# A plain first block of 512 tokens in a Strassen MLP, with its weight units made in the ring

**Profiler page.** The page is one execution under the profiler, slowest core; times in us unless marked ns, Lnnn a source line. Parts: engine busy times, 40 slices in busy tenths (PEclk is TensorE's granted clock), DMA queues, the critical chain, the costliest instruction groups (busy, mean ns, idle before and its releaser), DMA issues.

```text
span 1626.1 us, 26501 instructions
## 1 busy us (share of the span) xinstructions
PE 1544.0 (95%) x9696; PEld 1392.5 (86%) x9696; DVE 920.7 (57%) x1659; ACT 612.1 (38%) x1140; POOL 488.7 (30%) x303
## 2 busy tenths in 40 slices
PE   5799999999999999999877899999999999999998
PEld 4799999999999999999866688888888888888797
DVE  6656464646465544688758743494249523842363
ACT  4555555554545454344343242213222322222122
POOL 3435151425252425666437412121003100300010
PEclk9999999999999999999978999999999999999999
DMA  8441414232323121577568985664357435742594
GB/s 191 116 117 33 115 44 101 58 87 69 84 81 73 41 80 67 186 243 247 205 207 276 323 299 193 240 210 166 104 201 237 147 102 184 244 143 94 174 362 135
DMA packets 203070, 255.19 MB, mean 157 GB/s; under 512 B 123173, under 2 KB 144870, under 8 KB 200934
## 3 DMA queue, kind: packets, MB, share of 16 engines
q1 hardware_dynamic: 201926, 254.02, 49.4%
q10 hardware_dynamic: 1056, 0.00, 0.0%
HBM read 193.16 MB, written 60.82 MB: 156 GB/s over the span
## 4 chain that ended last, share of the span: by engine, by line
PE 76%; DMA 8%; DVE 6%; POOL 4%; issue 3%; ACT 2%; SPq 2%; DVEq 0%; ACTq 0%; POOLq 0%
PE bank L321 23%; PE bank L323 23%; PE bank L322 23%; DMA x2T<-x_scratch 3%; PE bank L853 2%; DMA w_scratch<-h_split 2%; PE bank L880 1%; POOL xk_lo L1911 1%; DMA ring<-w_scratch 1%; POOL xr_lo L1906 1%; PE bank L866 1%; PE bank L1012 1%; PE bank L1002 1%; DVE qmax L1488 1%; DVE kmix L1434 1%
## 5 line engine op out<-in xcount | busy, mean ns | idle before, releaser
L321 PE MATMUL bank<-uf,ring 128*128 128x512 f32 (+1 forms) x560 | 216.0, 386 | 21.1 <-DMA ring<-w_scratch 17.9
L321 PE MATMUL bank<-ring,h_split 128*128 128x512 f32 x576 | 224.4, 390 | 0.0
L323 PE MATMUL bank<-ring,h_split 128*128 128x512 f32 x576 | 224.1, 389 | 0.0
L322 PE MATMUL bank<-ring,h_split 128*128 128x512 f32 x576 | 224.1, 389 | 0.0
L322 PE MATMUL bank<-uf,ring 128*128 128x512 f32 (+1 forms) x560 | 211.1, 377 | 0.0
L323 PE MATMUL bank<-uf,ring 128*128 128x512 f32 (+1 forms) x560 | 210.7, 376 | 0.0
L2018 POOL TENSOR_TENSOR unT<-unT 128x1024 f32<-128x1024 f32 (+1 forms) x20 | 44.6, 2241 | 413.7 <-DVE uf L1803 348.6
L321 PE MATMUL bank<-sq_hi,wv_hi 128*128 128x288 f32 x512 | 161.7, 316 | 5.8 <-DVE sq_lo L1614 5.8
L321 PE MATMUL bank<-xk_hi,wk_hi 128*128 128x288 f32 x512 | 158.8, 310 | 7.7 <-DVE sq_lo L1614 6.0
L1619 DVE SCALAR_TENSOR_TENSOR bank<-bank,relu 128x288 f32<-128x288 f32 x128 | 59.1, 461 | 168.9 <-ACT relu L1208 168.7
L323 PE MATMUL bank<-xk_hi,wk_lo 128*128 128x288 f32 x512 | 152.3, 297 | 0.0
(11 more groups left out here) (188 smaller groups left out, 3656.5 us busy)
## 6 DMA issues: line engine op xcount, KB each, us to landing
ring<-w_scratch SPq DMA_DIRECT2D x214, 512.0 KB, 4.3
w_scratch<-h_split SPq DMA_DIRECT2D x22, 512.0 KB, 6.0
kn<-in_k SPq DMA_DIRECT2D x64, 144.0 KB, 3.3
vn<-in_v SPq DMA_DIRECT2D x64, 144.0 KB, 3.7
x_scratch<-x2o SPq DMA_DIRECT2D x64, 144.0 KB, 2.0
x2f_scratch<-x2f SPq DMA_DIRECT2D x32, 288.0 KB, 2.6
x2fT<-x2f_scratch SPq DMA_DIRECT2D x8, 1152.0 KB, 7.8
x2T<-x_scratch SPq DMA_DIRECT2D x8, 1152.0 KB, 7.6
```

Source lines behind the costliest of these rows:

```text
L321: nc.tensor.matmul(out_, l_hi, r_hi, start=first, stop=False)
L322: nc.tensor.matmul(out_, l_hi, r_lo, start=False, stop=False)
L323: return nc.tensor.matmul(out_, l_lo, r_hi, start=False, stop=last)
```

**Starting point.**

| | before |
|---|---|
| median of three runs | 1623.41 us |
| the profiled execution's own time | 1627.91 us |
| its span | 1626.1 us |
| PE busy | 1544.0 us (95%) |
| DVE / ACT / POOL busy | 920.7 / 612.1 / 488.7 us |
| DMA moved | 255.19 MB |
| DMA issues ring<-w_scratch | 214, of 512 KB each |
| share of PE in the chain that ended last | 76% |
| share of DMA in that chain | 8% (x2T<-x_scratch 3%, w_scratch<-h_split 2%, ring<-w_scratch 1%) |

**Task.**

```python
def _moe2_ref(x, w_ch1, w_ch2):            # x: what linear attention and a gated MLP gave
    X = np.fft.fft(x, axis=1)
    X = np.fft.fft(X, axis=2)
    u = x + np.real(X).astype(np.float32)
    mu = np.mean(u, axis=-1, keepdims=True)
    var = np.mean((u - mu) ** 2, axis=-1, keepdims=True)
    un = (u - mu) / np.sqrt(var + 1e-06)
    ch = np.maximum(un @ w_ch1, 0.0) @ w_ch2      # w_ch1: 512 x 2048, w_ch2: 2048 x 512
    return (u + ch).astype(np.float32)
```

**Modification.** The odd group of 512 tokens moves from the end to the beginning, and is done plainly there: 16 steps, each an up product over all 512 features (12 matmuls of 512 columns) and a down product (12 matmuls). For this block the units of A11, A12, A21, A22 and w_ch2 are split in the ring slots from which TensorE uses them; those that later blocks need (all but A21's) are also stored from there. Meanwhile GpSimd makes the 16 sums of weights, which are split in a buffer of their own and stored. The four Strassen blocks follow; all of their units come from HBM. In the Fourier stage x2T gets a second buffer, so that the load for the next batch is issued at the start of a batch; the loads of A21 and A22 move behind that stage, since the second buffer lies in their place, and the early units are made one batch later.

```diff
-    NB = (NG + 1) // 2
+    NB = (NG - 1) // 2 + 1
...
-    w1_raw = sb(root, "w1_raw", [P, 4, 4, CH])
+    w1_near = sb(root, "w1_near", [P, 2, 4, CH])
+    x2T_at = ExitStack()
+    x2T_odd = sb(x2T_at, "x2T_odd", [P, NC, S])
+    x2T_at.close()
+    w1_far = sb(root, "w1_far", [P, 2, 4, CH])
...
+    sums_at = ExitStack()
+    sums_pad = sb(sums_at, "w_unused", [P, HF, BLK])
+    w_sum = sb(sums_at, "w_sum", [P, 4, 4, CH])
+    w_split = sb(sums_at, "w_split", [P, STAGED, 2, CH], F32R)
+    sums_at.close()
...
+    first_units = []
+    for f in range(-1, NH):
+        if f >= 0:
+            first_units.append((None, f))
+        if f % 2 and f < 0 or f % 2 == 0 and f + 2 < NH:
+            u = (f + 2) // 2
+            first_units += [(A11, u), (A12, u)] if u < 4 else [(A21, u - 4), (A22, u - 4)]
...
+    def freed_at(n):
+        q, u = first_units[n]
+        return u + 2 if q is None else 2 * (u + (4 if q >= A21 else 0)) + 1
+
+    def made_at(f):
+        return [n + RINGW for n in range(FIRST_UNITS - RINGW) if freed_at(n) == f]
...
+    def unit_hi(n):
+        q, u = first_units[n]
+        if q is None:
+            nc.scalar.wait_ge(w2_in[u % 2], DMA * (u // 2 + 1))
         else:
...
+            nc.scalar.wait_ge(w1_in[q], DMA * 4)
+        if n >= RINGW:
+            unit_used(nc.scalar, n - RINGW)
+            after(nc.scalar, w_stored[n % RINGW], stores(n - RINGW))
+        nc.scalar.copy(ring[:, n % RINGW, 0], raw_unit(n)).then_inc(w_hi_done, 1)
+
+    def unit_lo(n):
+        e = nc.gpsimd if n % 2 else nc.vector
+        e.wait_ge(w_hi_done, n + 1)
+        e.tensor_tensor(ring[:, n % RINGW, 1], raw_unit(n), ring[:, n % RINGW, 0].bitcast(F32),
+                        ALU.subtract).then_inc(w_lo_done[n % 2], 1)
...
+    def sum_hi(k):
+        if k == 0:
+            nc.scalar.wait_ge(pq_full, NT * B)
+            nc.scalar.wait_ge(u_added, NT * B)
+        nc.scalar.wait_ge(w_added, k + 1)
+        after(nc.scalar, s_stored[k % STAGED], DMA * (k // STAGED))
+        nc.scalar.copy(w_split[:, k % STAGED, 0], w_sum[:, k // 4, k % 4]).then_inc(s_hi_done, 1)
...
+        def mlp_first():
+            for u in range(4):
+                load_w1(A21, u)
+            for u in range(4):
+                load_w1(A22, u)
+            for f in (2, 3):
+                load_w2(f)
+            for f in range(1, NH + 2):
+                for n in made_at(f):
+                    store_unit(n)
+                    q, x = first_units[n]
+                    if q is None and x + 2 < NH:
+                        load_w2(x + 2)
+                if f >= 4 and f - 4 < len(SUMS):
+                    store_sum(f - 4)
...
+                if f == 6:
+                    load_ures(0)
+            for k in range(NH - 2, len(SUMS)):
+                store_sum(k)
...
+        def mlp_first():
+            def up(f):
...
+                for k in range(NC):
+                    w, b = ring[:, at[k // 2] % RINGW], uf[k // 2]
+                    a = slice(256 * (k % 2) + f % 2 * P, 256 * (k % 2) + (f % 2 + 1) * P)
+                    mm = split3(bank[4 + f % 2][:], w[:, 0, a], w[:, 1, a], b[:, 0, k % 2], b[:, 1, k % 2], k == 0, k == NC - 1)
+                mm.then_inc(up_full, 1)
...
+            up(0)
+            up(1)
+            for f in range(NH):
+                if f == NH - 2:
+                    turn(1, range(2))
+                if f == NH - 1:
+                    turn(1, range(2, NJ))
+                down(f)
+                if f + 2 < NH:
+                    up(f + 2)
...
+        def mlp_first():
+            for f in range(NH):
+                act.wait_ge(up_full, f + 1)
+                after(act, h_used, f - STAGED + 1)
+                if f == 0:
+                    act.wait_ge(pq_full, NT * B)
+                act.activation(h_split[:, f % STAGED, 0], bank[4 + f % 2][:], ACT.Relu).then_inc(h_hi_done, 1)
+                for n in made_at(f):
+                    unit_hi(n)
+                if f >= 3:
+                    sum_hi(f - 3)
...
+        def mlp_first():
+            for f in range(NH + 2):
+                for n in made_at(f):
+                    if n % 2:
+                        unit_lo(n)
+                if f in (2, 3, 4, 5):
+                    for k in range(4 * (f - 2), 4 * (f - 2) + 4):
+                        add_form(k)
+                if f >= 3 and f - 3 < len(SUMS) and (f - 3) % 2:
+                    sum_lo(f - 3)
+            sum_lo(len(SUMS) - 1)
```

More of the change, by code:

```diff
@@ L55, in build @@
     STAGED = 4
-    W1_UNITS = 4 * PH
     KV = P + 2
@@ L225, in build @@
     x2f_stored = [sem(f"x2f_stored{i}") for i in range(2)]
-    x2T_in, x2fT_in = sem("x2T_in"), sem("x2fT_in")
+    x2T_in = [sem(f"x2T_in{i}") for i in range(2)]
+    x2fT_in = sem("x2fT_in")
     sum_done, diff_done2 = sem("sum_done"), sem("diff_done2")
@@ L235, in build @@
     u_stored = [sem(f"u_stored{i}") for i in range(NU)]
-    un_in, ures_in = sem("un_in"), sem("ures_in")
+    un_in = [sem(f"un_in{i}") for i in range(2)]
+    ures_in = sem("ures_in")
     norm_step = sem("norm_step")
@@ L248, in build @@
     o_ready, o_stored = sem("o_ready"), sem("o_stored")
-    w1_in = [sem(f"w1_in{i}") for i in range(EARLY + 1)]
+    w1_in = [sem(f"w1_in{i}") for i in range(4)]
     w2_in = [sem(f"w2_in{i}") for i in range(2)]
[L251 to L255, removed]
+    w_hi_done, s_hi_done, w_added = sem("w_hi_done"), sem("s_hi_done"), sem("w_added")
+    w_lo_done, s_lo_done = ([sem(f"{x}_lo_done{i}") for i in range(2)] for x in "ws")
+    w_stored = [sem(f"w_stored{i}") for i in range(RINGW)]
+    s_stored = [sem(f"s_stored{i}") for i in range(STAGED)]
     ring_in = [sem(f"ring_in{i}") for i in range(RINGW)]
@@ L341, in build @@
     A11, A12, A21, A22 = range(4)
[L342 to L374, removed]
@@ new lines, in build, with w1_raw, raw_unit, kept @@
+    FIRST_UNITS = len(first_units)
+    unit_at = {x: n for n, x in enumerate(first_units)}
+    SUMS = [(j, u) for j in (2, 3, 4, 5) for u in range(4)]
+    def w1_raw(q, u):
+        return (w1_near, w1_far)[q // 2][:, q % 2, u]
+    def raw_unit(n):
+        q, u = first_units[n]
+        return stage[:, u % 2] if q is None else w1_raw(q, u)
+    def kept(n):
+        return first_units[n][0] != A21
+    def stored_as(n):
+        q, u = first_units[n]
+        return W1_UNITS + u if q is None else (0, 4, None, 24)[q] + u
@@ new lines, in stores, with unit_stored @@
+    def stores(n):
+        return DMA * sum(kept(i) for i in range(n % RINGW, n + 1, RINGW))
+    def unit_stored(e, r):
+        if 8 <= r < 24:
+            k = r - 8
+            e.wait_ge(s_stored[k % STAGED], DMA * (k // STAGED + 1))
+        else:
+            n = unit_at[(None, r - W1_UNITS) if r >= W1_UNITS else (A11, r) if r < 4 else (A12, r - 4) if r < 8 else (A22, r - 24)]
+            e.wait_ge(w_stored[n % RINGW], stores(n))
+    def freed_at(n):
+        q, u = first_units[n]
+        return u + 2 if q is None else 2 * (u + (4 if q >= A21 else 0)) + 1
@@ L427, in halves @@
[L427 to L434, removed]
+        after(e, w_lo_done[1], n // 2)
+    def sum_hi(k):
[5 more added lines that the diff above has]
+        nc.scalar.copy(w_split[:, k % STAGED, 0], w_sum[:, k // 4, k % 4]).then_inc(s_hi_done, 1)
@@ new lines, in sum_lo, with sums_split, add_form @@
+    def sum_lo(k):
+        e = nc.gpsimd if k % 2 else nc.vector
+        e.wait_ge(s_hi_done, k + 1)
+        e.tensor_tensor(w_split[:, k % STAGED, 1], w_sum[:, k // 4, k % 4], w_split[:, k % STAGED, 0].bitcast(F32),
+                        ALU.subtract).then_inc(s_lo_done[k % 2], 1)
+    def sums_split(e, n):
+        e.wait_ge(s_lo_done[0], (n + 1) // 2)
+        after(e, s_lo_done[1], n // 2)
+    def add_form(k):
+        pool = nc.gpsimd
+        j, u = SUMS[k]
+        if k == 0:
+            pool.wait_ge(pq_full, NT * B)
+            all_stored(pool, B)
+            for q in range(4):
+                pool.wait_ge(w1_in[q], DMA * 4)
+        if j in (3, 5):
+            pool.wait_ge(w_added, k - (4 if j == 3 else 8) + 1)
+        x, y, op = {2: (w1_raw(A21, u), w1_raw(A22, u), ALU.add), 3: (w_sum[:, 0, u], w1_raw(A11, u), ALU.subtract),
+                    4: (w1_raw(A11, u), w1_raw(A21, u), ALU.subtract), 5: (w1_raw(A12, u), w_sum[:, 1, u], ALU.subtract)}[j]
+        pool.tensor_tensor(w_sum[:, k // 4, u], x, y, op).then_inc(w_added, 1)
@@ L436, in turn_bank, with at_turn, ups, hs @@
+    def at_turn(m, j):
+        return (m + 1) // 2, (m + 1) % 2
+    def ups(n):
+        return NH + GROUPS * (n - 1) if n else 0
+    def hs(n):
+        return NH + 2 * NH * (n - 1) if n else 0
+    def outs_before(n):
+        return NJ + 2 * NJ * (n - 1) if n else 0
+    def first_group(n):
+        return NJ * (2 * n - 1) if n else 0
     def turn_bank(m, j):
@@ L439, in near_tiles @@
     def near_tiles(m):
-        return NJ * ((m + 1) // 2)
+        return NJ * (m // 2 + 1) if m else 0
     def is_near(m, j):
```

(239 more changed lines are left out.)

294 lines of the change are left out of this document (101 added, 193 removed).

**Estimate beforehand.** The prediction took TensorE to bound the kernel from its first MLP matmul on. Its terms, 1623.4 - 42 - 2 - 5 + 12, gave about 1587 us; it predicted 1588 us, range 1574 to 1608.

**After the run.** Change in run time: -0.76%.

The changed kernel takes 1610.96 us (1607.86 to 1613.82), against 1623.41 us before; the ratio is 0.9924, 95% interval 0.9907 to 0.9941. The forecast was 1588 us, 1574 to 1608: the direction was right, the gain of 12.5 us is about a third of the 35 that were forecast.

The account below looks back on a forecast made before the run.

Parts of the forecast that it names:

- about 42 us: First Strassen block before: loss to ring loads of weights just stored, its tokens and lowered clocks, about 42 us, to be removed.
- 87 us of matmuls: Plain block at the front: 192 + 192 matmuls of 512 columns, 87 us, hardly changing TensorE's work.
- the half block at the end: Last half block before: matmuls of 40 and 43.5 us plus some 5 of waits, in all 89 us.
- The sum: Whole kernel: 1623.4 - 42 - 2 - 5 + 12, about 1587 us.
- 12 us for DMA queueing, the cold start and the entry of the first Strassen block: Plain block and first Strassen block's entry: new costs of queueing, cold start and entry, 12 us together.
- - 2: MLP: 2 us taken off in the sum; last half block, 89 us, exchanged for a plain block, 87 us.
- The named limit: Plain block: DMA at 320 GB/s, against 346 GB/s at share 0.97 in the trace, so queueing was called likely.
- The bound on the other side: Plain block: DMA limit delays slot reuse, TensorE stalls 4 us in 16 steps, 64 us; about 1639 us; slower 0.06.
- The second x2T buffer: Fourier stage: second buffer may return most of the 6.9 us of waits for x2T; 5 us in the sum.

**Why the prediction was half right.**

**What was right: where the gain comes from.** The forecast saw that the first Strassen block of the kernel before lost about 42 us, in waits for weights just stored, for its tokens and in slow matmuls between them, and that a plain block in front, 87 us of matmuls, costs no more TensorE time than the half block at the end. The traces bear both out. In the kernel before the first Strassen block took 207.8 us, with 12.9 us in six waits for the ring, 7.7 in one for its tokens and a granted clock of 0.92, and the next two took 167.0 each, 41 less, as these starts of up products tell (the first block starts at 822.87 us, the fourth at 1364.57):

```profile
1030.66 0.39 PE L321 MATMUL bank<-uf,ring 128*128 128x512 f32 x1
...
1197.62 0.39 PE L321 MATMUL bank<-uf,ring 128*128 128x512 f32 x1
```

With the change nine waits for the ring (17.9 us) fell to one of 8.1, and TensorE's busy time fell by 5 us (1544.0 to 1538.9). From the first MLP matmul to the end the kernel before took 803.2 us, the changed one 788.2.

**What failed: the size of the new waits.** The sum allowed 12 us for DMA queueing, the cold start and the entry of the first Strassen block together. Counted in the trace they are near 29, and the measured time missed the forecast mainly for that:

- at the entry, 8.05 us for the first ring load, and 2.6 us because the 12 matmuls behind it ran 0.43 us apart instead of 0.227 (granted clock 0.82 from 920 to 960 us);
- two products later 7.99 us for the split of the third product's operand, and 2.5 us of slow matmuls behind it;
- inside the plain block 1.98 and 2.27 us, and 1.6 us of slow matmuls behind each;
- the cold start, 0.1 us in this execution.

With 29 in place of 12 the forecast's sum over the MLP, 803.2 - 42 - 2 + 29, gives the 788.2 us measured. So of the 24 us by which the sum was short, 17 are these waits, and about 3 the second x2T buffer (below). The rest, some 4.5 us, would fit another slip: the 42 us were read from an execution of 1627.91 us and taken off a median of 1623.41. No run shows where that execution was slower.

**The main cause of the shortfall is the order of SyncE's queue, not the DMA engines' bandwidth.** In this kernel one queue issues all DMAs in program order, and an issue that waits for a semaphore held up all behind it. The first block's loads stood behind the store of the sixteenth sum, which GpSimd finished at 920.25 us, while TensorE was through with the plain block at 918.08; the first load went out at 920.75, and with the loads moved ahead of those stores, each still waiting for all that it waited for, at 911.03. (The sixteenth sum was late since ScalarE made its high half behind its copies of the next tokens; no run moved that.) The load of the next tokens stood behind eleven ring loads, which wait for TensorE's own progress, and 2 MB of another load; VectorE waited 10.35 us for it, in order ahead of what TensorE needed. With the ring loads issued earlier alone the kernel took 1603.18 us, with the tokens' load alone 1602.88, with both 1590.88, against 1610.96: 20.1 us by the medians, 22 by the ratios to the kernel before (0.9786 against 0.9924), where the entry had lost 21.1. The same bytes were moved. So the mechanism and the 42 us stand; the 12 us should have been 29 for the order as it was written. That the kernel with both loads moved came within 3 us of the forecast is in part luck: some 8 us of new waits were left where 12 had been allowed, and the two other misses, 7.5 us, went the other way.

**The named limit was the wrong one.** The forecast blamed queueing at the DMA engines, since 28 MB in 87 us is 320 GB/s. Over its 97 us the plain block ran at 273 GB/s and a DMA share of 0.75, and at 327 GB/s between 860 and 900 us, with TensorE busy 39.79 of 40 us. With both loads moved, 920 to 960 us shows 399 GB/s and no wait of TensorE at all. There was queueing at the engines: in the second wait the tokens' load took 11.5 us to land, at a DMA share of 0.95. But with both loads moved it took 11.8 us, and TensorE didn't wait for it, because it was issued earlier. The Trainium skill, page "DMA: Bandwidth & Descriptors", section "Where 436 GB/s comes from", puts the ceiling of the ports into SBUF at 435 GB/s, and the 399 lies below it; it also names about 358 GB/s as a core's HBM limit for such transfers, which the 399 exceeds in this kernel on one core, so here the measurement decides. The bound on the other side that the forecast named, some 4 us lost in each of 16 steps because slow stores hold back ScalarE, did not occur: inside the plain block TensorE waited twice, 4.25 us in all.

**The small waits in the plain block were GpSimd's order, again not DMA.** Its four sums in a row, about 1.4 us each, stood ahead of the low half of a unit that TensorE needed. With the sums spread over nine steps, besides both loads moved, those low halves started at 840.45 and 851.25 us instead of 843.38 and 858.85, and both waits left the trace. The time of that kernel, 1587.77 us against 1590.88 with the loads moved alone, is no proof, since the intervals overlap.

**The second x2T buffer was put too high, 5 us for 2 to 4.** It did remove all six waits for x2T (6.9 us), but waits for y_lo rose from 3.9 to 7.3 us: in the last Fourier batch VectorE came some 4 us earlier to a buffer of u and waited 5.21 us (3.02 before) for it to be stored, as the trace names it. The MLP began 1.9 us earlier (820.96 against 822.87). That term was read from the traces alone; the buffer was not undone in a run. The first matmul of the MLP lies between 819.03 and 821.01 us in the five traces with this Fourier stage, so against the one trace of before the gain is 1.9 to 3.8 us.

**What to carry to other kernels.**

When work moves to a place where everything is busy, write down the order of each queue there, that of the DMA issues above all, and ask of each entry what it waits for and who stands behind it. A load whose slot is free belongs ahead of a store whose data are not ready. A low DMA share just before TensorE waits for a DMA (0.62 ahead of the 8.05 us wait) points to order, not bandwidth. A high one doesn't exclude order: it was 0.95 around the second wait, and an earlier issue of one load removed that wait too. Moving one load tells the two apart.

**What was not expected of the hardware.**

VectorE's small instructions grew several times longer while GpSimd was at work. In the kernel with both loads moved and GpSimd's sums spread over nine steps, GpSimd adds without a pause from 854.94 to 860.89 us, and again from 865.04 to 871.06; VectorE's timeline there has four-column operations of 1.05 to 1.23 us, while the reciprocal among them, at 0.17 us, is not touched, and the normalization of four tiles takes 5.80 us:

```profile
857.16 0.17 DVE L1833 RECIPROCAL nrm<-nrm 128x4 f32<-128x4 f32 x1
857.36 1.05 DVE L1835 TENSOR_TENSOR nrm<-nrm 128x4 f32<-128x4 f32 x1
...
859.69 1.23 DVE L1839 TENSOR_SCALAR nrm<-nrm 128x4 f32<-128x4 f32 x1
...
865.55 5.80 DVE L1845 TENSOR_SCALAR un<-un,mv,nrm 128x512 f32<-128x512 f32 x4
```

In the changed kernel, with GpSimd idle from 893.43 to 896.40 us, the same operations took 0.16 to 0.17 us. The same normalization took 2.89 us beside 1.24 us of GpSimd's work; with GpSimd idle, in the kernel with both loads moved, it took 1.91 (the last line):

```profile
894.10 0.16 DVE L1831 TENSOR_TENSOR nrm<-nrm 128x4 f32<-128x4 f32 x1
...
896.53 2.89 DVE L1841 TENSOR_SCALAR un<-un,mv,nrm 128x512 f32<-128x512 f32 x4
```

```profile
950.82 1.91 DVE L1845 TENSOR_SCALAR un<-un,mv,nrm 128x512 f32<-128x512 f32 x4
```

The Trainium skill, page "SBUF — State Buffer", section "Who interferes with whom", says that VectorE's operations with two SBUF inputs, or in a mode that uses two ports, contend with GpSimd's for a pair of ports that the two share, which is an exclusive lock: one has it for a whole instruction, and the other waits. The 1.05 to 1.23 us for a 0.16 us operation, somewhat less than one GpSimd addition, are in keeping with that; no run took the additions away by themselves. This slowing is a likely source of the new 1.65 us wait for h_split at 872.09 us in that kernel, which came right behind the 5.80 us; no run tried that by itself.
